# Low halves of three moving operands: from GpSimd to VectorE, from the second block on

### Which function is being tuned?

```python
x = attn_out.transpose(0, 2, 1, 3).reshape(B * S, H * D)      # 2304 x 512
# first layer                                                  # w_in 512 x 2048, w_out 2048 x 512
h = x @ w_in
g = np.where(h > 0.0, h, np.exp(np.minimum(h, 0.0)) - 1.0)
x = g @ w_out
# second layer
h = x @ w_in2
g = h * np.clip(h + 3.0, 0.0, 6.0) / 6.0
out = g @ w_out2
```

### What does the change do?

From the second block on, VectorE takes T3, T4 and B22 too: T3 between `keep_c12` and the clip of the last step of a block, T4 behind the clip, B22 behind `g_low` in the first step of the next block. GpSimd has no work after the first block's operands and weights. The waits of `x_sums` and of TensorE follow the new owner.

```diff
     def on_pool(self, x, k):
-        return x == 0 or k in (T3, T4, B22)
+        return x == 0
...
-            for x in range(1, LAYERS * n_blocks):
-                for k in (T3, T4, B22):
-                    xo_low(x, k)
...
-                dve.wait_ge(xo_lo_pool, st.low(x - 1, T4))
                 if x > 1:
-                    dve.wait_ge(xo_lo_dve, st.low(x - 1, T1))
+                    dve.wait_ge(xo_lo_dve, st.low(x - 1, T4))
+                else:
+                    dve.wait_ge(xo_lo_pool, st.low(0, T4))
...
                 g_low(q - 1)
+                if real and i == 0 and x > 0:
+                    xo_low(x, B22)
                 if real and i == 2 and x > 0:
                     keep_out(x - 1)
...
                 if real:
                     keep_c12(q)
+                if change:
+                    xo_low(x + 1, T3)
                 if q < st.per_layer:
                     clip(q)
+                if change:
+                    xo_low(x + 1, T4)
```

### Where does the old version spend its time?

How to read it: one execution, slowest core, us unless ns; L and a number is a source line. 1 busy time by engine, 2 the same in 40 slices (tenths; PEclk the granted TensorE clock), 3 DMA queues, 4 the chain that set the end, 5 groups by cost and what they waited for, 6 DMA issues and landing times.

```text
span 997.5 us, 15776 instructions
## 1 busy us (share of the span) xinstructions
PE 985.1 (99%) x6354; PEld 929.1 (93%) x6354; DVE 535.3 (54%) x630; ACT 411.2 (41%) x554; POOL 118.0 (12%) x83
## 2 busy tenths in 40 slices
PE   8999999999999999999999999999999999999998
PEld 8999999998899999999999989999999999999997
DVE  5566666665757644355353577665643335333332
ACT  2444445554553533324332346445443334433322
POOL 1221275550000110001100011000110000100000
PEclk9999999999999999999999999999999999999999
DMA  2322221255575675445363434765874653637311
GB/s 76 103 68 71 71 70 46 65 212 201 204 270 212 273 282 225 162 186 201 147 233 139 178 138 153 266 245 223 314 277 177 265 194 156 231 125 288 133 69 64
DMA packets 43573, 174.92 MB, mean 175 GB/s; under 512 B 21376, under 2 KB 21504, under 8 KB 31232
## 3 DMA queue, kind: packets, MB, share of 16 engines
q1 hardware_dynamic: 43360, 174.11, 46.8%
q10 hardware_dynamic: 160, 0.07, 0.0%
HBM read 123.31 MB, written 50.86 MB: 175 GB/s over the span
## 4 chain that ended last, share of the span: by engine, by line
PE 93%; DVE 3%; ACT 1%; DMA 1%; issue 1%; SPq 0%; ACTq 0%; DVEq 0%
PE out_ps L1057 39%; PE up_ps L1031 34%; PE kv_ps L967 7%; PE num_ps L990 6%; PE proj_ps L942 5%; PE qT_ps L979 1%; PE qT_ps L1000 1%; DMA qk_raw<-qk 1%; DVE g_lo L820 0%; ACT g_hi L565 0%; DMA w_twice<-w_phi 0%; DVE t_up L812 0%; DVE u L724 0%; DVE row_max L716 0%; ACT t_up L553 0%
## 5 line engine op out<-in xcount | busy, mean ns | idle before, releaser
L1031 PE MATMUL up_ps<-xo_hi,w_ring 128*128 128x384 f32 x1344 | 375.5, 336 | 4.3 <-DVE h_up L842 2.4
L1057 PE MATMUL out_ps<-g_hi,d_ring 128*128 128x512 f32 (+1 forms) x1536 | 332.2, 338 | 0.0
L1057 PEld LDWEIGHTS out_ps<-g_hi,d_ring 128*128 128x128 f32 x1536 | 253.1, 188 | 26.8
L1031 PEld LDWEIGHTS up_ps<-xo_hi,w_ring 128*128 128x128 f32 x1344 | 246.3, 188 | 10.7 <-issue 6.6
L1031 PE MATMUL up_ps<-xo_lo,w_ring 128*128 128x384 f32 x672 | 225.9, 336 | 0.0
L1057 PE MATMUL out_ps<-g_lo,d_ring 128*128 128x512 f32 (+1 forms) x768 | 198.1, 339 | 0.0
L572 ACT ACTIVATE taps<-up_ps 128x384 f32<-128x384 f32 x144 | 70.8, 491 | 199.6 <-PE up_ps L1031 198.8
L1057 PEld LDWEIGHTS out_ps<-g_lo,d_ring 128*128 128x128 f32 x768 | 131.2, 188 | 17.1
L1031 PEld LDWEIGHTS up_ps<-xo_lo,w_ring 128*128 128x128 f32 x672 | 126.2, 188 | 4.5
L820 DVE TENSOR_TENSOR g_lo<-t_up,g_hi 128x1536 fp32r<-128x1536 f32 x48 | 84.4, 1759 | 45.4 <-ACT g_hi L565 45.4
L427 POOL TENSOR_TENSOR xo_lo<-x_sum,xo_hi 128x768 fp32r<-128x768 f32 x14 | 27.7, 1982 | 570.7 <-ACT xo_hi L522 570.7
(11 more groups left out here) (76 smaller groups left out, 931.8 us busy)
## 6 DMA issues: line engine op xcount, KB each, us to landing
w_ring<-up_split SPq DMA_DIRECT2D x32, 1792.0 KB, 8.0
d_ring<-down_split SPq DMA_DIRECT2D x32, 1024.0 KB, 8.0
up_split<-w_ring SPq DMA_DIRECT2D x16, 1792.0 KB, 6.7
down_split<-d_ring SPq DMA_DIRECT2D x16, 1024.0 KB, 8.9
qk_raw<-qk SPq DMA_DIRECT2D x32, 288.0 KB, 4.3
w_raw<-w_up SPq DMA_DIRECT2D x16, 512.0 KB, 8.9
d_raw<-w_down SPq DMA_DIRECT2D x16, 512.0 KB, 6.8
v_ones<-v SPq DMA_DIRECT2D x32, 145.0 KB
```

What stands on the lines that cost most here:

```text
L1031: last = nc.tensor.matmul(up_ps[:, bank, 0:HALF], w_ring[:, q % RING, s, cols], o[:, b, k, :], start=(first and m == 0), stop=(m == 5), sk ...
L1057: last = nc.tensor.matmul(out_ps[:, at:at + piece.stop - piece.start], d_ring[:, q % RING, s, r, cols], g[:, q % 2, r, piece], start=(i == ...
```

### How long did it take before?

| | before |
|---|---|
| time of the profiled execution | 999.27 us |
| span in the profile | 997.5 us |
| TensorE matmuls busy | 985.1 us (99%) |
| VectorE busy | 535.3 us (54%) |
| ScalarE busy | 411.2 us (41%) |
| GpSimd busy | 118.0 us (12%) |
| granted TensorE clock | 1.0 |
| one low half of an operand (128 x 768), VectorE | 0.95 us |
| the same on GpSimd (min, max) | 1.81, 2.69 us |
| clip of line 829, at 325.52 and at 341.30 us | 0.96 and 2.27 us |
| exponential of line 553 on ScalarE | 1.49 us |
| low half of the weights, line 795, 128 x 1280, at 585.99 and at 604.70 us | 1.49 and 3.13 us |

### What did the forecast say?

The prediction took TensorE to bound the kernel, busy 985.1 of 997.5 us. Gains of 1.65 + 0.3 us at the change of layer, about 2.0 us, with nothing elsewhere, gave 996.4 us, range 995.0 to 998.4.

### Did it help?

Run time stayed within half a per cent, down by 0.21%.

The kernel after takes 996.65 us (median; 994.93 to 997.9), beside 998.3 us for the kernel before on the same chip (996.94 to 1000.06). The ratio, estimated from the 13 executions of each, is 0.9979, 95% interval [0.9971, 0.9987]: 0.13 to 0.29% faster. The two medians by themselves are 1.65 us apart, 0.17%.

The account below looks back on a forecast made before the run.

Parts of the forecast that it names:

- the bound of 0.2%: Whole kernel: faster by over 0.2% chance 0.47, within 0.2% 0.48, slower by over 0.2% 0.05; gain right at that bound.
- TensorE bounds the kernel: Whole kernel: TensorE busy 985.1 of 997.5 us at granted clock 1.0; GpSimd's subtractions matter only where TensorE waits.
- The stretch of a weight sum from 0.41 to 2.06 us: Line 786 at 590 us: GpSimd running beside it adds 1.65 us, delaying line 842's addition; TensorE stands still 1.75 us.
- the 0.1 to 0.3 us that was forecast to remain: Line 842's addition: with GpSimd silent it starts near 591.46 us, TensorE still waiting about 0.1 to 0.3 us.
- TensorE's gap of 0.3 us one step later: Step after the 1.75 us wait: weights' low half takes 3.13 us beside GpSimd, 1.49 alone; 0.3 us gain.
- the 0.7 us of the forecast: Same later step: even with B22's 0.95 us moved there, VectorE comes out about 0.7 us earlier.
- Nothing is gained or lost at the other four changes of block: Other four changes: no such stall; T3 costs 0.95 us but clip falls 2.27 to 0.96; T4 lies under ScalarE's exponential.
- 0.1 us of delay were forecast: Second layer's changes of block: activation moves by about 0.1 us, within slack, no gain or loss.
- GpSimd needs 1.81 to 2.69 us: Each of 15 moved subtractions: GpSimd's time against VectorE's 0.95 us; about 14 us more on VectorE, 54% busy.
- The way to be slower: Layer change: stretch not GpSimd's doing, T3 and B22 add some 1.9 us, 1000.3 us; slower by over 0.2% chance 0.05.

### Why was the prediction right?

The forecast was 996.4 us, the measured time 996.65 us, and the ratio of 0.9979 is the forecast gain of 2.0 us out of 998. The gain lay as near to the bound of 0.2% as the prediction said, and the interval, 0.13 to 0.29%, holds the bound: which side the gain is on can't be told. That the two times agree to 0.25 us is in part luck, as the start of single executions alone moved by up to 2.2 us; the firmer test is the distance between two instructions in the traces, where 1.97 us stand against the forecast 2.0.

**The main cause.** GpSimd's subtractions, which read their operands from SBUF, hold up the VectorE instructions beside them: weight sums and low halves, which have two inputs in SBUF, and the clip. At the change of layer, where VectorE sums and splits new weights too, that delayed two additions that TensorE waits for. Without GpSimd's three subtractions there, TensorE gets through that stretch (between the same two down-products) in 31.90 instead of 33.87 us, and that 1.97 us is the gain. Moving the three at that place alone gives it all (31.90 us; 995.82 us beside 998.82 for the kernel before); moving the other twelve gives nothing (33.86 us; 998.83 us). Three GpSimd subtractions whose output nobody uses, added to the changed kernel, take it away again (34.31 us; 999.83 us), so neither late data from GpSimd nor a semaphore between the engines is behind it. With two GpSimd memsets, which write SBUF and read none, in place of each of these, the gain is back (31.91 us; 996.62 us).

The Trainium skill, SBUF — State Buffer, section "Who interferes with whom", says that a VectorE instruction with two SBUF inputs contends with a GpSimd instruction that reads SBUF and not with one that only writes it. The runs agree on both halves: beside an unused GpSimd subtraction a weight sum that takes 0.42 us alone took 1.57 us, and beside GpSimd memsets it took 0.42 us.

**Step by step.**

- TensorE bounds the kernel, at 99% and a granted clock of 1.0: held. So only its waits count: from 320 us on it waited for the one VectorE addition 2.0 us in all in the kernel before, and 0.3 us in the kernel after.
- The stretch of a weight sum from 0.41 to 2.06 us is GpSimd's doing, and costs TensorE about 1.65 us: held. The sum takes 0.42 us after, and TensorE's stop shrank from 1.75 us to a gap of 0.34 us, just above the 0.1 to 0.3 us that was forecast to remain. The condition was put too widely: the prediction had VectorE stretch whenever GpSimd runs, and beside GpSimd memsets it did not (0.42 us). Since all fifteen instructions in question read SBUF, the sum didn't suffer.
- TensorE's gap of 0.3 us one step later goes, though VectorE has one more low half of 0.95 us (operand B22) there: held. Counted from the same down-product, the addition starts 3.16 us earlier (609.22 - 588.72 before, 605.61 - 588.27 after), since VectorE also arrived earlier; the 0.7 us of the forecast were this step's share alone.
- Nothing is gained or lost at the other four changes of block: held. The two kernels stay 0.46, 0.45 and 0.45 us apart from 304 over 431 to 588 us, and behind the change of layer the rest of the span takes 374.9 and 374.8 us. The low half of T3 ahead of the clip costs nothing since the clip falls from 2.27 to 0.95 us; the activation of the first new block even starts 0.61 us earlier (345.12 - 304.16 before, 344.05 - 303.70 after). In the second layer, where no clip shrinks, T3 and T4 fit into the pause for ScalarE: the activation starts 101.62 us after the same down-product in both (724.21 - 622.59 and 721.79 - 620.17); 0.1 us of delay were forecast.
- "GpSimd needs 1.81 to 2.69 us": true of the records, wrong as a price. The long ones are not slower work. In the trace of before the subtraction at 719.05 us took 2.34 us because it began under a VectorE subtraction (718.74 us, 0.95 us long), and the one at 722.22 us, under none with two SBUF inputs, took 1.85 us. The sum didn't rest on it.

The way to be slower (the stretch not GpSimd's doing, so that 1.9 us come on top) would have needed the weight sums to stay at 2.06 us; they fell to 0.42 us.

### What carries over to other kernels?

An instruction whose record is far longer than its twin's, with no wait shown before it, may stand inside its own duration: look at what the other engine ran just then (2.06 us beside a GpSimd subtraction, 0.41 us elsewhere). Work moved from GpSimd to VectorE costs VectorE less than its own duration where the two overlapped: 14 us were added here and VectorE's busy time rose by 2.3 us. And price such a move only where the bounding engine waits: three subtractions out of fifteen carried the whole gain, and the same move elsewhere changed nothing.

### What did the runs show of the hardware that was not expected?

- VectorE doesn't run slower beside GpSimd, it stands until GpSimd is through, and then does its work. In the trace of before, GpSimd's subtractions ran from 590.23 us for 1.88 us and from 603.80 us for 2.68 us. VectorE's sum that began at 590.33 us took 2.06 us; the rows ahead of it and in the second place:

```profile
590.00 0.42 DVE L785 TENSOR_TENSOR w_raw<-w_raw 128x256 f32<-128x256 f32 x1
...
603.03 1.76 DVE L820 TENSOR_TENSOR g_lo<-t_up,g_hi 128x1536 fp32r<-128x1536 f32 x1 [0.97 <-ACT g_hi L565]
604.70 3.13 DVE L795 TENSOR_TENSOR w_ring<-w_raw,w_ring 128x1280 fp32r<-128x1280 f32 x1
```

  GpSimd ends at 592.11 us and VectorE's sum 0.28 us later; GpSimd ends at 606.48 us and VectorE's low half 1.35 us later. Both are the plain durations (0.41 and 1.49 us) less 0.13 or 0.14 us. It goes the other way as well: GpSimd's subtraction at 603.80 us took 2.68 us with a VectorE subtraction running until 604.79 us. The Trainium skill, SBUF — State Buffer, section "SBUF: two separate sides", has whichever starts first keep the shared ports for the whole instruction; the instructions begun at 590.33 and 603.80 us, each second and each long, agree.
- A start in the record is not yet the hold. In the kernel with three unused GpSimd subtractions the first of them began at 589.94 us, under a VectorE sum that ran from 589.64 to 590.06 us, and two more VectorE sums that began after it, at 589.97 and 590.31 us, took their plain 0.42 us; the next one, at 590.76 us after a short pause, stood for 1.57 us. By start in the record alone GpSimd would have gone before both; so the start that the rule speaks of is not the start that the profile shows. The pause is not shown to be what let it in: in the trace of before it got in between two sums without one (590.00 and 590.33 us above).
- An addition with one input in PSUM doesn't take part. In the trace of before (VectorE and GpSimd at a change of block in the second layer) both rows overlap and neither is longer than usual:

```profile
721.96 0.56 DVE L847 TENSOR_TENSOR h_up<-taps,up_ps 128x384 f32<-128x384 f32 x1 [2.26 <-PE up_ps L1031]
722.22 1.85 POOL L427 TENSOR_TENSOR xo_lo<-x_sum,xo_hi 128x768 fp32r<-128x768 f32 x1 [0.83 <-ACT xo_hi L522]
```

- The start of an execution scatters: the first down-products began between 246.58 and 248.79 us in six traces, more than the whole gain. The earliest of them is the kernel with the three subtractions moved at the change of layer alone, and its first key product of the attention shows the whole shift already:

```profile
13.33 4.44 PE kv_ps L973 x40
```

The kernel after has it at 15.15 us. In the earliest trace the fifteen projection matmuls ahead of it, from 6.1 us on, have records of 0.28 us (all but the first), begun about every 0.12 us, and in the other five traces 0.41 us, begun every 0.21 us, with a granted clock of 1.0 in all of them; over the fifteen that is about 1.4 us. What decides it is not shown. A distance between two instructions of the bounding engine, 33.87 against 31.90 us, tells such kernels apart where single times don't.
